# The first network of a fused kernel: batches 1 to 3 in four chunks of 432 tokens instead of six of 256 and 320

**Profile.** The page is one execution under the profiler, slowest core; times in us unless marked ns, Lnnn a source line. Parts: engine busy times, 40 slices in busy tenths (PEclk is TensorE's granted clock), DMA queues, the critical chain, the costliest instruction groups (busy, mean ns, idle before and its releaser), DMA issues.

```text
span 920.2 us, 16312 instructions
## 1 busy us (share of the span) xinstructions
PE 898.4 (98%) x5776; PEld 861.4 (94%) x5776; DVE 597.4 (65%) x1266; ACT 476.7 (52%) x1077; POOL 361.8 (39%) x464
## 2 busy tenths in 40 slices
PE   6798999999999999999999999999999999999998
PEld 5688999999999999999999999998999998999997
DVE  7787787766655666553344786884776774776740
ACT  6786877766655666543223544542444442444421
POOL 6899666655535354420012324231224231223200
PEclk9999999999999999999999999999999999999999
DMA  6743322231211212000032432221321111121101
GB/s 216 247 148 108 99 91 73 68 97 43 84 49 53 83 56 80 13 2 29 13 115 68 135 111 83 70 80 59 124 70 46 51 66 68 46 69 47 46 1 68
DMA packets 28463, 70.82 MB, mean 77 GB/s; under 512 B 3280, under 2 KB 11520, under 8 KB 28288
## 3 DMA queue, kind: packets, MB, share of 16 engines
q1 hardware_dynamic: 28384, 69.78, 23.0%
HBM read 59.88 MB, written 9.88 MB: 76 GB/s over the span
## 4 chain that ended last, share of the span: by engine, by line
PE 96%; issue 1%; DVE 1%; ACT 1%; DMA 0%; SPq 0%; POOL 0%; ACTq 0%
PE bank L1673 29%; PE bank L1514 25%; PE bank L1680 16%; PE bank L1534 8%; PE bank L1465 6%; PE bank L1495 5%; PE bank L1481 5%; PE bank L1565 1%; PE bank L1586 0%; PE bank L1575 0%; DMA x_raw<-in_s 0%; DMA f_qk<-x_raw 0%; DVE soft L1199 0%; DVE xs_lo L1137 0%; DVE soft L1116 0%
## 5 line engine op out<-in xcount | busy, mean ns | idle before, releaser
L1514 PE MATMUL bank<-xs_hi,w_hi 128*128 128x256 f32 (+1 forms) x576 | 174.5, 303 | 1.0 <-ACT h_raw L782 0.7
L1514 PE MATMUL bank<-xs_hi,w_lo 128*128 128x256 f32 (+1 forms) x576 | 170.5, 296 | 0.0
L1514 PE MATMUL bank<-xs_lo,w_hi 128*128 128x256 f32 (+1 forms) x576 | 170.4, 296 | 0.0
L643 POOL TENSOR_SCALAR soft<-soft,rden 128x384 f32<-128x384 f32 (+4 forms) x144 | 90.2, 645 | 115.7 <-DVE rden L1103 111.3
L1514 PEld LDWEIGHTS bank<-xs_hi,w_hi 128*128 128x128 f32 x576 | 109.0, 189 | 2.1 <-issue 1.3
L1514 PEld LDWEIGHTS bank<-xs_lo,w_hi 128*128 128x128 f32 x576 | 109.2, 190 | 0.8
L1514 PEld LDWEIGHTS bank<-xs_hi,w_lo 128*128 128x128 f32 x576 | 109.0, 189 | 0.0
L1125 DVE TENSOR_TENSOR pt_lo<-bank,pt_hi 128x384 fp32r<-128x384 f32 (+4 forms) x144 | 71.0, 503 | 49.5 <-ACT pt_hi L750 48.2
L1116 DVE CUSTOM_DVE_ANT_0 soft<-bank,causal 128x384 f32<-128x384 f32 (+4 forms) x144 | 79.5, 560 | 35.6 <-PE bank L1465 34.6
L738 ACT ACTIVATE soft<-soft,neg_max 128x384 f32<-128x384 f32 (+4 forms) x144 | 88.5, 615 | 20.3 <-DVE neg_max L1116 19.3
L1465 PE MATMUL bank<-qk_st 128*128 128x256 f32 (+3 forms) x352 | 80.6, 341 | 8.8 <-issue 6.0
(11 more groups left out here) (148 smaller groups left out, 2218.8 us busy)
## 6 DMA issues: line engine op xcount, KB each, us to landing
qk_raw<-in_qk SPq DMA_DIRECT2D x32, 576.0 KB, 3.7
raw_even<-in_w SPq DMA_DIRECT2D x18, 512.0 KB, 3.8
raw_odd<-in_w SPq DMA_DIRECT2D x17, 512.0 KB, 3.3
w_raw<-in_w SPq DMA_DIRECT2D x16, 384.0 KB, 3.9
v_raw<-in_v SPq DMA_DIRECT2D x32, 160.0 KB, 2.2
y_raw<-y_dram SPq DMA_DIRECT2D x3, 1536.0 KB, 7.2
out<-o_stage SPq DMA_DIRECT2D x18, 256.0 KB, 2.0
raw_even<-in_w SPq DMA_DIRECT2D x6, 256.0 KB, 3.4
```

Source lines behind the costliest of these rows:

```text
L643: nc.gpsimd.tensor_scalar(part, part, rden[n % 2][:, i:i + 1], 1.0, ALU.mult, ALU.mult).then_inc(prob_done, 1)
L1514: ins = nc.tensor.matmul(up_ps[g][:, 0:width1(c)], up1_w(w, f, g, kc), x[:, kc, 0:width1(c)], start=(kc == 0 and at == 0), stop=(kc == KC ...
```

**Old kernel.**

| | before |
|---|---|
| median of 3 runs | 924.57 us (924.05 to 924.8) |
| profiled execution, its own time | 922.02 us |
| its span | 920.2 us, 16312 instructions |
| PE busy | 898.4 us (98%), 5776 matmuls |
| DVE busy | 597.4 us (65%) |
| ACT busy | 476.7 us (52%) |
| POOL busy | 361.8 us (39%) |
| chain that ended last | PE 96%; second network up 29%, first network up 25%, second network down 16%, first network down 8% |

**Reference program.**

```python
def _attn_ref(q, k, v, s):
    scores = scale * np.matmul(q, k.transpose(0, 1, 3, 2))
    cum = np.cumsum(np.maximum(s, 0.0), axis=-1)
    bias = -(cum[:, :, :, None] - cum[:, :, None, :])
    scores = np.where(causal, -1000000000.0, scores + np.minimum(bias, 0.0))
    scores = scores - np.max(scores, axis=-1, keepdims=True)
    attn = np.exp(scores)
    attn = attn / (np.sum(attn, axis=-1, keepdims=True) + 1e-09)
    return np.matmul(attn, v)

x = attn_out.transpose(0, 2, 1, 3).reshape(2304, 512)
h = max(max(x @ w1, x @ w2), x @ w3)      # first network, 512 -> 768
y = h @ w_out                             # 768 -> 512
out = (y @ w_a) * (y @ w_b) @ w2_out      # second network, 512 -> 1536 -> 512
```

**Patch.** Batch 0 keeps its two chunks. The 1728 tokens of batches 1 to 3 become four chunks of 432 that cross the batches' borders: x is kept in a ring of 864 columns per 128 features, where each batch has a base column, and a chunk's result is stored in one or two pieces. Chunks 2 and 3 are spread over eight slots each in the order of `sparse_slot` (`DENSE = 4`), chunks 4 and 5 take slots 33 to 36 and 37 to 40. The transposed probabilities are packed (320 columns per key tile, and the first 256 queries in the room that is left), which frees memory, and the low part of one weight buffer of the second network lies elsewhere.

```diff
--- before.py
+++ after.py
@@ -30,8 +30,11 @@
 BANK = 512
 SPLIT = 256
 PARTED = BANK - SPLIT
-PT_STEP = SEQ - P
-PT_COLS = PT_STEP * (QT - 1) + SEQ
+
+
+REST = SEQ - SPLIT
+PT_COLS = REST * QT
+FRONT_PT = (REST * (QT - 1), REST * (QT - 2))
 ZERO = P * (QT - 1)
 
 
@@ -73,21 +76,27 @@
 
 
 
-CHUNK = [(0, SPLIT), (SPLIT, SEQ)] * BATCH
+
+
+WIDE = 3 * SEQ // 4
+PART = SEQ - WIDE
+MID = 2 * PART
+BASE = (0, PART, 0, MID)
+CHUNK = [(0, SPLIT), (SPLIT, SEQ), (PART, SEQ), (MID, MID + WIDE), (0, WIDE), (WIDE, 2 * WIDE)]
+LAST_BATCH = (0, 0, 1, 2, 3, 3)
+PIECES = [[(0, 0, SPLIT)], [(0, SPLIT, SEQ - SPLIT)], [(0, SEQ, WIDE)],
+          [(0, 2 * SEQ + MID, MID), (MID, SEQ + WIDE, PART)],
+          [(0, 2 * SEQ, MID), (MID, 3 * SEQ, PART)], [(0, 3 * SEQ + PART, WIDE)]]
+STORES = [sum(len(p) for p in PIECES[:c]) for c in range(len(PIECES) + 1)]
 N_CH1 = len(CHUNK)
-WIDE = SEQ - SPLIT
 FB1 = FF1 // P
 UP1 = 3 * KC * P
 W1_COLS = FB1 * UP1 + FB1 * DM
 GROUPS = 3 * FB1 + KC
 STEPS = 6
-FIRST = [1, 9, 17, 21, 25, 29, 33, 37]
+FIRST = [1, 9, 17, 25, 33, 37]
 N_SLOTS = FIRST[-1] + 4
-DENSE = 2
-
-
-def batch(c):
-    return c // 2
+DENSE = 4
 
 
 def place(n):
@@ -119,7 +128,7 @@
 def rest_of(n):
 
     c, e = place(n)
-    return c if c is not None and e == 0 and (c == 1 or c > 0 and c % 2 == 0) else None
+    return c if c is not None and e == 0 and 0 < c < N_CH1 - 1 else None
 
 
 def ahead_of(n):
@@ -135,7 +144,7 @@
 
 def x_job(c, kc):
 
-    return 2 * kc + 1 + HEADS * batch(c)
+    return 2 * kc + 1 + HEADS * LAST_BATCH[c]
 
 
 def sparse(n):
@@ -254,7 +263,6 @@
 
                 t_first = [early.enter_context(nc.sbuf_tensor(f"t_first{b}", [P, 2, HALF], F32)) for b in range(2)]
             w2_hi_even = sb("w2_hi_even", [P, SPLIT2], F32R)
-            w2_lo_even = sb("w2_lo_even", [P, SPLIT2], F32R)
             end_second = nc.sbuf_base
         pad = max(end_attn, end_second) - start
         ctx.enter_context(nc.sbuf_tensor("region1", [P, -(-pad // 64) * 16], F32))
...
@@ -302,6 +308,8 @@
             t_later = [sb(f"t_later{b}", [P, 2, HALF], F32) for b in range(2)]
             wd_hi = sb("wd_hi", [P, FB2 * DM], F32R)
             wd_lo = sb("wd_lo", [P, FB2 * DM], F32R)
+
+            w2_lo_even = sb("w2_lo_even", [P, SPLIT2], F32R)
             o_stage = [sb(f"o_stage{j}", [P, DM], F32) for j in range(OB)]
             g2_hi = sb("g2_hi", [P, FB2, HALF], F32R)
             g2_lo = sb("g2_lo", [P, FB2, HALF], F32R)
@@ -401,7 +409,7 @@
             return CHUNK[c][1] - CHUNK[c][0]
 
         def x_chunk(c, kc):
-            return x_raw[:, (batch(c) % 2) * KC + kc, CHUNK[c][0]:CHUNK[c][1]]
+            return x_raw[:, kc, CHUNK[c][0]:CHUNK[c][1]]
 
         def up1_w(w, f, g, kc):
             at = f * UP1 + (g * KC + kc) * P
@@ -422,8 +430,20 @@
             return t_first if c == 0 else t_later
 
         def pt_view(pt, i):
-            at, skip = (P * i, 0) if i < QT - 1 else (P, P * (i - 1))
-            return pt[:, at:at + PT_STEP * (i + 1)].rearrange("p (j n) -> p j n", j=i + 1)[:, :, skip:skip + ROWS[i]]
+            if i == 0:
+                return pt[:, FRONT_PT[0]:FRONT_PT[0] + P].rearrange("p (j n) -> p j n", j=1)
+            if i == 1:
+
+                step = FRONT_PT[0] + P - FRONT_PT[1]
+                skip = FRONT_PT[1] - (PT_COLS - 2 * step)
+                return pt[:, PT_COLS - 2 * step:].rearrange("p (j n) -> p j n", j=2)[:, :, skip:skip + P]
+            skip = P * i - SPLIT
+            return pt[:, 0:REST * (i + 1)].rearrange("p (j n) -> p j n", j=i + 1)[:, :, skip:skip + ROWS[i]]
+
+        def pt_at(pt, j, q0, q1):
+
+            at = REST * j + q0 - SPLIT if q0 >= SPLIT else FRONT_PT[j] + q0 - P * j
+            return pt[:, at:at + q1 - q0]
 
         def tr_view(m, k):
             i = tiles(m)[k]
@@ -516,10 +536,9 @@
                     load_w1(piece)
 
             def store_y(c, j):
-                b = batch(c)
                 sp.wait_ge(y_copied, KC * c + j + 1)
-                sp.dma_start(y_dram[:, j, b * SEQ + CHUNK[c][0]:b * SEQ + CHUNK[c][1]], y_stage[j][:, 0:width1(c)]
-                             ).then_inc(y_free[j], 16)
+                for col, token, count in PIECES[c]:
+                    sp.dma_start(y_dram[:, j, token:token + count], y_stage[j][:, col:col + count]).then_inc(y_free[j], 16)
 
             def load_y(c):
                 need(sp, yt_split, 7 * c)
@@ -562,7 +581,7 @@
                 if early == 0:
                     sp.wait_ge(x_done, N_JOBS)
                     for j in range(KC):
-                        sp.wait_ge(y_free[j], 16 * 3)
+                        sp.wait_ge(y_free[j], 16 * STORES[3])
                     load_y(0)
                     load_w2(0)
                     load_wd(0)
@@ -768,7 +787,7 @@
                 if f >= 2:
                     act.wait_ge(max2_done, FB1 * c + f - 1)
                 elif c > 0:
-                    act.wait_ge(y_free[f], 16 * c)
+                    act.wait_ge(y_free[f], 16 * STORES[c])
                 nc.scalar.activation(m_tmp[f % 2][:, 0:width1(c)], up_ps[0][:, 0:width1(c)], ACT.Copy
                                      ).then_inc(m_copied, 1)
 
...
@@ -1129,7 +1149,8 @@
                 dve.wait_ge(pv_tmp_done, x + 1)
                 to = 0 if x % 2 == 0 else DH
                 q0, q1 = queries(x)
-                nc.vector.tensor_tensor(x_raw[to:to + DH, head(x) % (2 * HEADS) // 2, q0:q1], pv_ps[to:to + DH, q0:q1],
+                base = BASE[head(x) // HEADS]
+                nc.vector.tensor_tensor(x_raw[to:to + DH, head(x) % HEADS // 2, base + q0:base + q1], pv_ps[to:to + DH, q0:q1],
                                         pv_tmp[to:to + DH, q0:q1], ALU.add).then_inc(x_done, 1)
 
             def x_lo(c, kc):
@@ -1147,7 +1168,7 @@
                 dve.wait_ge(mm1_done, GROUPS * c + 3 * f + 3)
                 dve.wait_ge(max1_done, FB1 * c + f + 1)
                 if f < 2 and c > 0:
-                    dve.wait_ge(y_free[2 + f], 16 * c)
+                    dve.wait_ge(y_free[2 + f], 16 * STORES[c])
                 nc.vector.tensor_tensor(h_raw[f % 2][:, 0:width1(c)], up_ps[2][:, 0:width1(c)],
                                         m_tmp[f % 2][:, 0:width1(c)], ALU.max).then_inc(max2_done, 1)
 
...
@@ -1476,9 +1499,9 @@
                 elif k == 1:
                     need(pe, x_done, m)
                 tr = tr_bank(m, k)
-                for j in reversed(range(i + 1)):
-                    at = OFF[i] + P * j
-                    ins = nc.tensor.transpose(tr[:, j * ROWS[i]:j * ROWS[i] + P], soft[m % 2][:, at:at + P], ident[:, :])
+                for at_block in reversed(range(i + 1)):
+                    at = OFF[i] + P * (1 - at_block if i == 1 else at_block)
+                    ins = nc.tensor.transpose(tr[:, at_block * ROWS[i]:at_block * ROWS[i] + P], soft[m % 2][:, at:at + P], ident[:, :])
                 ins.then_inc(tr_done, 1)
 
             def output(m):
@@ -1493,7 +1516,7 @@
                     for at, (j, pt) in enumerate(todo):
                         q0 = max(lo, P * j)
                         ins = nc.tensor.matmul(pv_ps[:, q0:hi], v_st[m % 2][:, j, :],
-                                               pt[:, PT_STEP * j + q0:PT_STEP * j + hi],
+                                               pt_at(pt, j, q0, hi),
                                                start=(at == 0), stop=(at == len(todo) - 1))
                 ins.then_inc(pv_done, 1)
 
```

More of the change, by code:

```diff
@@ L273, in program @@
             w1_lo = sb("w1_lo", [P, W1_COLS], F32R)
-            x_raw = sb("x_raw", [P, 2 * KC, SEQ], F32)
+            x_raw = sb("x_raw", [P, KC, 2 * WIDE], F32)
             xs_hi = sb("xs_hi", [P, KC, WIDE], F32R)
@@ L284, in program @@
                 cum_row = early.enter_context(nc.sbuf_tensor("cum_row", [N_HEADS, 6, SEQ], F32R))
+                ones, s_pos, cum_s = [early.enter_context(nc.sbuf_tensor(x, [N_HEADS, SEQ], F32))[:, :] for x in ("ones", "s_pos", "cum_s")]
             h_hi = sb("h_hi", [P, FB1, WIDE], F32R)
             h_lo = sb("h_lo", [P, FB1, WIDE], F32R)
-            ones = x_raw[0:N_HEADS, KC, :]
-            s_pos = x_raw[0:N_HEADS, KC + 1, :]
-            cum_s = x_raw[0:N_HEADS, KC + 2, :]
         with ExitStack() as second:
@@ L858, in sparse_slot @@
                     pt_hi_copy(m, 1)
-                lower(n + 1)
+                if live(n + 1):
+                    lower(n + 1)
                 exp(n, 2)
@@ L1277, in sparse_slot @@
                 neg_scores(n, 3)
-                split_q(n + 1)
+                if live(n + 1):
+                    split_q(n + 1)
                 if rows:
                     max_1(c, rows[0])
-                if tile_count(n) < QT:
+                if tile_count(n) == 3:
                     reciprocal(n)
-                split_k(n + 1)
+                if live(n + 1):
+                    split_k(n + 1)
                 if tile_count(m) == QT:
```

**After the run.** Run time went down by 0.51%.

| | kernel before | changed kernel | ratio, 95% interval |
|---|---|---|---|
| first comparison | 924.53 us (924.05 to 924.8, 4 runs) | 918.98 us (918.13 to 920.64, 4 runs) | 0.9949, 0.9937 to 0.9961 |
| second comparison | 924.65 us (921.95 to 925.33, 13 runs) | 919.91 us (918.7 to 921.0, 4 runs) | 0.9953, 0.9935 to 0.9971 |

The change makes the kernel faster by about 0.5%, 4.7 us where 7.7 us were forecast. Applied to 924.5 us the first ratio gives 919.9 us, just above the forecast range (914.5 to 919.5). The miss is narrow: the medians differ by 5.5 us in the first comparison and by 4.7 us in the second. The profiled execution of the changed kernel took 920.64 us, with a span of 918.7; it was the slowest of its four.

What follows compares the result with a forecast made beforehand. The prediction took TensorE to bound the kernel where the change acts, full at full clock. Batches 1 to 3 were to fall from 230.4 to 222.7 us, 7.7 us less with no new wait, giving 916.8 us, 8 times in 10 between 914.5 and 919.5.

Steps and rivals of the forecast that it cites:

- The term that was mis-sized: First network, batches 1 to 3: a 432-column matmul starts every 193.3 ns, so 230.4 us become 222.7, 7.7 us less.
- the forecast's line: First network's matmuls in unbroken runs: 0.417 ns a column plus 13.3 ns each, from 120.0 ns at 256 and 146.7 at 320.
- Unchanged attention: Slots 17 to 32: 7.0 us of filler and 5.1 of attention, 12.1 us each instead of about 14.7, softmax chain covered.
- Borders of chunks stay: Slots 33 to 40, chunks without attention between: a border costs 0.7 us, and that stays.
- The memory is free: Attention's packed transposed probabilities only save memory; scores, transposes and outputs keep their number and columns.
- The feared other side: Slots 17 to 32: softmax chain exposed by 0.6 us a slot, 9.6 us, ending at about 926.5 us; slower 0.05.

**Why the prediction was right in its mechanism and missed the size.**

**The main cause.** TensorE is full and pays for each matmul beyond its columns, 13.3 ns at 256 and 320 columns. Batches 1 to 3 of the first network now take 1152 matmuls of 432 columns instead of 864 of 256 and 864 of 320, for the same columns. At their spacing in unbroken runs these cost 864 x 120.0 ns + 864 x 146.7 ns = 230.4 us before and 864 x 195.0 ns + 288 x 196.5 ns = 225.1 us after: 5.3 us less. The stage that holds them (from the attention output of head 15 to the second network) went from 315.11 to 310.12 us, 5.0 us less, and to 310.13 in a second execution; by the medians the kernel gained 5.5 us in one comparison and 4.7 in the other (0.9949 and 0.9953 of before, together 0.9935 to 0.9971). With each matmul of two chunks halved again, 576 more, the kernel took 935.72 us instead of 919.91: 15.8 us more, where the spacing in the trace (two of 216 columns in 223.4 ns, one of 432 in 195.4) gives 16.1.

**The term that was mis-sized.** The forecast put a matmul of 432 columns at 193.3 ns, its columns at 2.4 GHz plus the 13.3 ns that both 256 and 320 columns showed, and so saw 7.7 us. It takes 195.0 ns up and 196.5 down. 864 x 1.7 ns + 288 x 3.2 ns = 2.4 us of the forecast gain went there, most of the 3 us missed. What makes the extra is open, and it is not the width alone. With other widths put in the same place of the changed kernel, the extra over the columns' own time is 12.1 to 13.6 ns from 256 to 320 columns, 15.0 to 16.3 from 408 to 448 and 18.4 at 512. But in the second network of the kernel before and of the changed one, 384 columns start every 173.3 ns in most unbroken runs and 512 every 227.0, 13.3 and 13.7 ns over. So even the widest matmuls in the trace of before agreed with the forecast's line. One difference that no run tried is the placement of the first network's inputs: their rows are 432 columns long instead of 320. Alone in their slots, matmuls of 256 columns start evenly in the kernel before (119 to 121 ns), and on the longer rows, in a kernel made from the changed one, unevenly (114 to 123 ns, 118.7 on average). The Trainium skill, "TensorE: Matmul & The Clock Gate", section "Back-to-back issue gap", gives a gap of columns / 2.4 + 2.5 ns for an isolated matmul once the clock is up; by it 576 fewer matmuls would save an estimated 1.4 us. The measured stage saved 5.0, so the measurement decides against it for these float32r matmuls.

**Unchanged attention, right.** A slot is the attention work of one head with a share of the first network between. The forecast had slots 17 to 32 shrink from about 14.7 to 12.1 us with no new wait, although each head gets half as many filler matmuls. From the output of head 15 to that of head 31 the kernel took 194.67 us after (12.2 a slot) and 235.56 before (14.7). Take off the first network's matmuls at the spacings above, 112.5 and 153.6 us, and 82.1 and 82.0 us are left for the attention. The new order costs nothing.

**Borders of chunks stay, right.** The forecast kept a wait of 0.7 us where one chunk of tokens follows another with no attention between. TensorE waited 0.7 us at such a border before and 1.1 us at two now, 0.8 the longest.

**The memory is free, right as far as it was tried.** With the packed probabilities and the moved buffers alone, the kernel took 0.9994 of the time before (0.9984 to 1.0004). The longer rows of the first network's inputs were not in that kernel. With them, slots 1 to 16 took 161.06 us against 161.17 before, so they cost nothing at 256 and 320 columns; at 432 they are not excluded as the cause of the extra.

**The feared other side did not come.** Had the shorter slots exposed the softmax by 0.6 us each, 9.6 us would show in those 16 slots; they have 0.1 us (82.1 against 82.0).

**The rest is scatter from execution to execution.** After TensorE has stood still for 3 us at about 40 us, the granted clock is at the 1.2 GHz level for most of 4 us in some executions and not in others. It cost 1.1 us in the traces. Executions of the kernel before spread from 921.95 us (mean clock 1.000) to 925.33 (0.996), wider than half of the gain. In the first pair of traces the kernel before had kept its clock and the changed one had not, so the two single executions differ by 1.5 us of span where the stage shows 5.0. The second network's own time also varied, 411.7 us in the one trace of before and 412.0 to 413.0 in six others with five different programs. In the first pair the difference sits in the matmuls of 384 columns: the gaps between neighbouring ones sum to 252.5 us before and 253.9 after, more in a few stretches only. What slows those stretches is open.

**What to carry to other kernels.**

Where TensorE is full and the columns are given, fewer and wider matmuls pay, here by 5.0 us for 576 fewer. Price them from the spacing at the very width and with the very operands and buffers aimed at: a line through narrower widths missed by 1.7 to 3.2 ns a matmul, and so would the second network of the same kernel, where even 512 columns lie on the line. A trial kernel that changes the width of a few dozen matmuls gives that spacing in one trace. Splitting below about 256 columns is dear, since each matmul has its weight load: two of 216 took 28 ns more than one of 432. And compare one stage between two landmarks of the traces before comparing whole spans; here the stage repeated to 0.03 us where the whole time scattered by 3 us.

**What the runs showed of the hardware.**

- Spacing of float32r matmuls (128 x 128 weights, each with its own weight load) in a full queue of the first network, ns by columns: 111 to 113 from 192 to 240, 118.7 to 120.0 at 256, 126.6 at 272, 132.6 at 288, 139.8 at 304, 146.7 to 147.0 at 320, 168.7 at 368, 174.6 at 384, 177.0 at 392, 181.8 at 400, 189.1 at 416, 195.0 to 196.5 at 432, 202.9 at 448, 217.7 at 480, 231.7 at 512. In the second network it is 173.3 at 384 (in most unbroken runs) and 227.0 at 512. Per column that is 0.469 ns at 256, 0.458 at 320, 0.451 to 0.456 from 384 to 512 in the first network, and 0.443 at 512 in the second. In the first network of the changed kernel, then, wider matmuls bring almost nothing more per column beyond 384, and in the second they do.
- The floor of 111 to 113 ns up to 240 columns goes with the weight loads. Single matmuls start as little as 25 ns after the one before, in the kernel before 226 of 5776 within 100 ns, and of its loads only 3, none after 33 us; beside matmuls of 64 columns, 49 ns apart, the loads stay 0.11 us apart. The Trainium skill, "TensorE: Matmul & The Clock Gate", section "LDWEIGHTS (loading the stationary operand)", states that a weight load takes its columns / 1.2 ns, an estimated 106.7 ns for 128 columns; the floor lies 4 to 6 ns above that, so the traces agree roughly. No run changed the loads and kept the matmuls.
- The same 432 columns, alone in slots 33 to 40, cost 195.0 ns with the weights and inputs of the part up and 196.5 with those of the part down; in slots 17 to 32, between attention work, neighbouring starts are 196.9 and 197.9 ns apart on average. The cause was not sought.
- A stop of TensorE of 3.0 to 3.1 us at 38 to 42 us was followed by the 1.2 GHz level in four traces and not in two with the same stop in the program. In the seventh, with the memory alone changed, TensorE stood still for 1.5 us there; the granted clock had already fallen before (0.85 in 30 to 36 us, 0.79 in 36 to 40 us) and was full at 42 to 46 us; its way to the output of head 15 was no longer for it.
